# One-hot tiles with token columns in groups of two instead of four

**Profiler page.** How to read it: one execution, slowest core, us unless ns; L and a number is a source line. 1 busy time by engine, 2 the same in 40 slices (tenths; PEclk the granted TensorE clock), 3 DMA queues, 4 the chain that set the end, 5 groups by cost and what they waited for, 6 DMA issues and landing times. The chain is left out here.

```text
span 840.5 us, 25633 instructions
## 1 busy us (share of the span) xinstructions
PE 800.6 (95%) x7549; PEld 587.3 (70%) x7550; DVE 637.4 (76%) x1628; ACT 480.7 (57%) x1060; POOL 353.2 (42%) x396
## 2 busy tenths in 40 slices
PE   4999989887999999999999999999999999999994
PEld 3555554644467888777777777778777777777773
DVE  6788875388969898877777777777777777777772
ACT  2575664133645555556666666666666666666662
POOL 7000000001032323336566666666666666666642
PEclk9999999675999999999999999999999999999998
DMA  9898389998033333334444444544444544444441
GB/s 245 255 289 261 91 235 295 239 307 254 24 81 85 85 88 91 93 112 107 118 107 112 108 111 110 117 107 112 107 115 106 117 110 110 111 114 105 116 111 20
DMA packets 98724, 115.22 MB, mean 137 GB/s; under 512 B 13088, under 2 KB 71824, under 8 KB 98544
## 3 DMA queue, kind: packets, MB, share of 16 engines
q1 hardware_dynamic: 80512, 97.59, 40.9%
q0 software_dynamic: 17536, 16.91, 12.1%
q10 hardware_dynamic: 624, 0.04, 0.0%
HBM read 39.74 MB, written 27.77 MB: 80 GB/s over the span
## 5 line engine op out<-in xcount | busy, mean ns | idle before, releaser
L1781 PE MATMUL ps<-w2hl,x_ring 128*128 x1848 | 338.0, 326 | 0.0
L834 ACT ACTIVATE x_ring<-ps 128x512 f16<-128x512 f32 x462 | 250.6, 594 | 106.1 <-PE ps L1760 103.4
L1375 DVE SCALAR_TENSOR_TENSOR x_ring<-ps,x_ring 128x512 f16<-128x512 f32 x462 | 297.1, 685 | 18.1 <-ACT x_ring L834 14.9
L634 POOL DMA_INDIRECT stage<-pay_rows,row_id x146 | 142.6, 977 | 245.1 <-PE ps L1760 187.6
L1781 PEld LDWEIGHTS ps<-w2hl,x_ring 128*128 128x128 f16 x1848 | 170.6, 97 | 90.4 <-issue 0.2
L648 POOL DMA_INDIRECT out_rows<-x_ring,row_out x146 | 182.4, 1250 | 58.3 <-issue 42.5
L1785 PE MATMUL ps<-w2hl,x_ring 128*128 x1848 | 190.3, 246 | 1.0 <-DVE x_ring L1375 1.0
L1785 PEld LDWEIGHTS ps<-w2hl,x_ring 128*128 128x128 f16 x1848 | 159.4, 98 | 31.2 <-DVE x_ring L1375 1.6
L1760 PE MATMUL ps<-c,x_ring 96*128 96x128 f16 x1848 | 141.5, 219 | 0.8 <-DVE c L1368 0.8
L840 ACT ACTIVATE x_ring<-ps,scl 128x192 f32<-128x192 f32 x146 | 61.4, 420 | 116.1 <-PE ps L1785 116.1
L1760 PEld LDWEIGHTS ps<-c,x_ring 96*128 96x128 f16 x1848 | 119.8, 98 | 1.4 <-issue 1.3
(11 more groups left out here) (360 smaller groups left out, 740.4 us busy)
## 6 DMA issues: line engine op xcount, KB each, us to landing
x_ring<-a_room SPq DMA_DIRECT2D x231, 192.0 KB
out_rows<-zero SPq DMA_DIRECT2D x14, 768.0 KB, 8.4
x_ring<-in_x SPq DMA_DIRECT2D x6, 1536.0 KB, 8.7
stage<-in_moe_w SPq DMA_DIRECT2D x12, 768.0 KB, 8.9
a_room<-in_moe_w SPq DMA_DIRECT2D x8, 768.0 KB, 9.3
x_ring<-in_moe_w SPq DMA_DIRECT2D x6, 768.0 KB, 8.4
stage<-pay_rows,row_id POOLq DMA_INDIRECT x146, 2.8
out_rows<-x_ring,row_out POOLq DMA_INDIRECT x146, 2.3
```

What stands on the lines that cost most here:

```text
L634: g.indirect_dma_start(crow[:, n % CR, :], None, pay[:, :], bass.IndirectOffsetOnAxis(ap=row_id[:, n:n + 1], axis=0)).then_inc(g_in[n % CR ...
L834: a.activation(hh[:, m % 2, 4 * half:4 * half + 4, :].rearrange("p j q -> p (j q)"), ps[:, 2 + 2 * (m % 2) + half, :], ACT.Relu).then_inc( ...
L1375: last = v.scalar_tensor_tensor(hl[:, m % 2, 4 * half:4 * half + 4, :].rearrange("p j q -> p (j q)"), ps[:, 2 + 2 * (m % 2) + half, :], 0. ...
L1781: t_.matmul(ps[:, 6 + b % 2, 0:2 * D], hh[:, m % 2, j, :], w, start=k == 0 and j == 0, stop=False)
```

**Timings so far.**

| what | value |
|---|---|
| median of 3 runs | 840.88 us (840.86 to 844.58) |
| the profiled execution's own time | 842.58 us |
| its span | 840.5 us |
| TensorE (PE) matmul busy | 800.6 us, 95% |
| VectorE (DVE) busy | 637.4 us, 76% |
| ScalarE (ACT) busy | 480.7 us, 57% |
| GpSimd (POOL) busy | 353.2 us, 42% |
| mean granted TensorE clock | 0.967 |

**Reference program.**

```python
def _moe2_ref(x, w_gate, w_noise, noise, w1, w2):
    N, D = x.shape                      # 14336, 192
    E = w_gate.shape[1]                 # 8
    logits = x @ w_gate
    noise_scale = np.log1p(np.exp(x @ w_noise))
    noisy_logits = logits + noise_scale * noise
    top2 = np.argpartition(-noisy_logits, 2, axis=1)[:, :2]
    ...
    out = np.zeros((N, D), dtype=np.float32)
    for e in range(E):
        for k in range(2):
            mask = top2[:, k] == e
            if not mask.any():
                continue
            h = np.maximum(x[mask] @ w1[e], 0.0)
            out[mask] += top2_w[mask, k, None] * (h @ w2[e])
    return out.astype(np.float32)
```

**Patch.** A one-hot tile of eight token columns is stored as groups of `HH` token columns, with the row or block number outside and the token column innermost. `HH` goes from 4 to 2, so there are four groups instead of two. TensorE, which takes one token column at a time, reads every second float16 (steps of 4 bytes) instead of every fourth (8 bytes), both for weights and for the moving operand. VectorE's operands have innermost runs of two values instead of four. The helper tiles `iota_g` and `cell_of`, which hold each number `HH` times, are half as wide. All element counts of the one-hot tiles are the same.

```diff
-    HH = 4
+    HH = 2
...
-        hot1 = gates[:, 0:NB * HG].bitcast(F16).rearrange("p (s h b t) -> p s h b t", s=2, h=2, t=HH)
+        hot1 = gates[:, 0:NB * HG].bitcast(F16).rearrange("p (s h b t) -> p s h b t", s=2, h=HG // HH, t=HH)
...
-        hotR = st16[:, 0:2 * P * HG].rearrange("p (s h r t) -> p s h r t", s=2, h=2, t=HH)
-        hotB = st16[:, 2 * P * HG:2 * (P + 2 * NB) * HG].rearrange("p (s a h b t) -> p s a h b t", s=2, a=2, h=2, t=HH)
+        hotR = st16[:, 0:2 * P * HG].rearrange("p (s h r t) -> p s h r t", s=2, h=HG // HH, t=HH)
+        hotB = st16[:, 2 * P * HG:2 * (P + 2 * NB) * HG].rearrange("p (s a h b t) -> p s a h b t", s=2, a=2, h=HG // HH, t=HH)
...
                 def halves(x, n):
-                    return x.rearrange("p (h t) -> p h t", h=2).unsqueeze(2).to_broadcast([P, 2, n, HH])
+                    return x.rearrange("p (h t) -> p h t", t=HH).unsqueeze(2).to_broadcast([P, HG // HH, n, HH])
 
                 def ids(n):
-                    return iota_g[:, 0:n, :].unsqueeze(1).to_broadcast([P, 2, n, HH])
+                    return iota_g[:, 0:n, :].unsqueeze(1).to_broadcast([P, HG // HH, n, HH])
...
-                v.tensor_tensor(hot1[:, par, :, :, :], cell_of[:, :, :].unsqueeze(1).to_broadcast([P, 2, NB, HH]), halves(pos_h[:, 0, at], NB), ALU.is_equal
+                v.tensor_tensor(hot1[:, par, :, :, :], cell_of[:, :, :].unsqueeze(1).to_broadcast([P, HG // HH, NB, HH]), halves(pos_h[:, 0, at], NB), ALU.is_equal
```

More of the change, by code:

```diff
@@ L244, in soft_then_top2_moe @@
         lid, lout = (gates[:, 2 * F + (4 + i) * LB:2 * F + (5 + i) * LB] for i in range(2))
-        hot1L = gates[:, 0:LB * HG].bitcast(F16).rearrange("p (s h b t) -> p s h b t", s=2, h=2, t=HH)
-        hotBL = st16[:, 2 * P * HG:2 * (P + 2 * LB) * HG].rearrange("p (s a h b t) -> p s a h b t", s=2, a=2, h=2, t=HH)
+        hot1L = gates[:, 0:LB * HG].bitcast(F16).rearrange("p (s h b t) -> p s h b t", s=2, h=HG // HH, t=HH)
+        hotBL = st16[:, 2 * P * HG:2 * (P + 2 * LB) * HG].rearrange("p (s a h b t) -> p s a h b t", s=2, a=2, h=HG // HH, t=HH)
         lacc = [ps[:, 1, 128 + x * 128:128 + x * 128 + 2 * LB] for x in range(2)]
@@ L1316, in halves @@
                 def halves(s, n):
-                    return s.rearrange("p (h t) -> p h t", h=2).unsqueeze(2).to_broadcast([P, 2, n, HH])
+                    return s.rearrange("p (h t) -> p h t", t=HH).unsqueeze(2).to_broadcast([P, HG // HH, n, HH])
                 def ids(n):
-                    return iota_g[:, 0:n, :].unsqueeze(1).to_broadcast([P, 2, n, HH])
+                    return iota_g[:, 0:n, :].unsqueeze(1).to_broadcast([P, HG // HH, n, HH])
                 wait(dve, lhot_used, q - 1)
```

**Effect.** The edit saved 0.9% of the run time.

The kernel took 832.22 us (median of 11 runs), against 840.88 us before: a ratio of 0.991, with a 95% interval of 0.9889 to 0.9931. That is 8.7 us, or about 0.9%, faster (5.8 to 9.3 us by the interval); the forecast was 835.0 us.

The account below looks back on a forecast made before the run. The prediction took both engines as close to binding in the table stage and TensorE as always busy in the list blocks; gains of 1.5 + 4.5 = 6 us gave 835.0 us, range 831.5 to 839.5.

Parts of the forecast that it names:

- both terms: Table stage gains 1.5 us and list blocks 4.5 us, together 6 us.
- the column step of 8 bytes, not the array, sets the cost of a lookup: Table stage: a lookup keeps 250 ns at clocks 0.5 and 1.0, so its 8-byte step sets 0.9 ns a column.
- a lookup would take 116 ns at the full clock: Table stage: if 4-byte steps run at full rate, a lookup takes about 116 ns, some 235 at the low clock.
- the table stage gives 1.5 us: Table stage: VectorE then binds alone; lookups end near 235.0 instead of 236.3, given as 1.4 us, summed as 1.5.
- up to 0.6 more: Table stage: extra gain in us if VectorE now waits a little for TensorE in each round.
- VectorE would bind in the list blocks and leave 4.5 of 6.3 us: List blocks: 0.45 us per step over 14 steps is 6.3 us; VectorE may start to bind, so 4.5 counted.
- VectorE keeps its 730 ns: VectorE's compares and products keep element counts and 16-bit types, so 730 ns stays; two values are still adjacent.
- the strongest way to slower: Runs of two cost VectorE its pair rate: rounds from 2.0 to about 3.6 us, some 35 us added, 876 us.
- TensorE, at 60% of the stage, might be granted the low clock: Milder risk: TensorE, working about 60% of the table stage, gets 0.5 again and starts blocks slowly, costing 1 to 3 us.

**Why the prediction was right, and where its sizes were off.**

The main cause of the measured outcome: at the full clock TensorE took twice as long over a moving operand of float16 read by steps of 8 bytes as over one read by steps of 4. With 8 bytes a lookup, the product of a one-hot tile of weights and 278 moving columns, came every 250 ns and one of 122 columns every 112 ns; with 4 bytes they come every 127 and 60 ns. TensorE set the pace in both places: in the table stage eight lookups took 2.01 us, against 1.90 for a round of VectorE, and in the blocks that make the lists it was never idle. So the kernel went from 840.88 to 832.22 us (ratio 0.991, 0.9889 to 0.9931). Measured between the same instructions, 2.5 us were gained in the table stage and 6.1 in the list blocks. The forecast had the mechanism and took both terms too small, 1.5 and 4.5 us, so the result came in near the fast end of its range, 831.5 us.

- **That the column step of 8 bytes, not the array, sets the cost of a lookup: right, and shown.** The argument was that lookups came 250 ns apart at both granted clocks. Steps of 4 bytes confirm it at the low clock too: 225 ns there, so that the step of 8 bytes cost 25 ns at a clock of 0.50 and 123 at 1.00. With the moving tiles alone in groups of two the kernel took 830.89 us against 838.27 for the kernel before on the same chip (ratio 0.9905), which is all of the gain within the noise; with the weights alone in groups of two it took 838.8 us (ratio 0.999), which is none. With groups of eight, steps of 16 bytes, the lookups came 496 and 220 ns apart and the kernel took 883.0 us. At the full clock the cost per column is 0.45 ns at 2 bytes (from 122 columns), 0.46 to 0.49 at 4 and 0.90 to 0.92 at 8; at 16 it is 1.80, and 1.78 at the low clock. From 4 bytes on that is one rate of 8 to 9 bytes per ns and partition, skipped bytes included. Why TensorE has this rate no run shows.
- **That a lookup would take 116 ns at the full clock: nearly.** It is 127 ns, and 225 at the low clock, where the forecast had 235. Steps of 4 bytes are a little slower than unit steps: the 34 matmuls on zeros of 384 contiguous columns took 5.69 us, one 326 ns, so (5.69 - 0.326)/33 = 163 ns or 0.42 ns a column, against 0.46. On a list lookup unit steps saved another 5 ns.
- **That the table stage gives 1.5 us: too small, by a wait that the forecast left at "up to 0.6 more".** The forecast took 1.4 us from the end of the stage, where its own figures, 236.3 and 235.0, give 1.3; measured from the start of the last compare to the copy of the table it is 1.3 (3.4 us instead of 4.8, before rounding 3.43 and 4.75). The other 1.1 us came from VectorE's rounds, 24.7 us instead of 25.8 for thirteen. The forecast took VectorE's 1.98 us a round for its own work. That is an average of 1.90 us in the first three rounds and 2.01 in the rest, in which it waited for TensorE. The profile before charged VectorE with no waiting, but its timeline had the wait: 0.76 us from the first to the second operation of a round, where an operation of the same length elsewhere was followed after 0.65. After the change it is 0.64.
- **That VectorE would bind in the list blocks and leave 4.5 of 6.3 us: wrong in size; 6.1 us came.** The forecast put VectorE's work in a block at 5.1 to 5.3 us and TensorE's at 5.9 less 0.45. Even by these figures VectorE stayed below TensorE; the 1.8 us that it took off followed from no row. In the trace after, TensorE is without idle time in these blocks, and a block lasts 5.4 us. VectorE's need can be estimated from the kernel with groups of one, where VectorE binds: a block lasts 6.24 us, and its four list operations take 1.29 us more than after (0.25 + 0.53 + 0.51), so with groups of two VectorE needs about 4.95 us, some 0.45 less than TensorE. Busy time overstates it, since the records of consecutive operations overlap: 0.73 us long, 0.65 apart.
- **That VectorE keeps its 730 ns: right.** It measured 732 ns. The forecast named the loss of the pair rate as the strongest way to slower. Such a loss exists one size further down: with groups of one the second operand repeats a single value by a step of 0, the three operations took 1308, 1216 and 1307 ns, and the kernel 867.3 us. The Trainium skill, VectorE: DVE Perf Modes, section "What auto-detection actually checks", asks for 16-bit tensors with step 1 or -1 for the mode that takes two elements a cycle; both groups of two (730 ns) and groups of one (1308 ns) agree with it.
- **That TensorE, at 60% of the stage, might be granted the low clock: did not happen here, but did in two experiments.** After the change the clock rose to 1.0 at about 209 us, while the first 24 lookups ran without a gap (205.4 to 210.4 us), and stayed there when TensorE's busy share fell to 60%. With groups of eight it stayed at 0.5 for the 58 us of the stage though the records show TensorE busy all the time. It rose only during the matmuls on zeros that follow, which took 8.39 us instead of 5.69, and the way to the first list lookup was 2.2 us longer. With groups of one it stayed at 0.5 too, with eight lookups in 2.01 us and then 1.58 us of waiting for VectorE. The matmuls on zeros lost 0.4 us by it; that the way to the lists was 1.3 us longer came from a wait for VectorE in the block before them, 2.26 us instead of 0.96.
- The Trainium skill, SBUF — State Buffer, section "Door 1: The DMA port swizzle", says that SBUF has lines of 16 bytes, that two hits in a line are enough for full bandwidth, and that an access that crosses to a new line pays a penalty. By that rule steps of 8 bytes, two to a line, would have been free for TensorE, and the change would have moved nothing. The measurement differs: 0.90 ns a column at 8 bytes against 0.46 at 4. The figures from 4 to 16 bytes also fit one price of about 1.8 ns for every 16 bytes passed; steps above 16 bytes, which would tell a price per byte from one per line, were not tried.

**What to carry to other kernels.**

Where TensorE's moving operand is read with gaps, compare its spacing in a full row with that of a contiguous matmul at both granted clocks; if it doesn't change with the clock, the step in bytes is the price. For float16 at the full clock four bytes were almost free here and eight cost double; at half the clock eight cost 250 ns against 225. Choose the innermost run as short as TensorE likes and as long as VectorE needs: two float16 values gave both engines their rate here, one halved VectorE's and four halved TensorE's. Whether a second engine will bind next is better read from the distance between starts of its operations, in rounds in which it waits for nobody, than from its busy time or from an average over all rounds.

**What the hardware showed that was not expected.**

- The length of a weight load depended on the step of the moving operand as much as on its own: 97 ns with both at 4 bytes, 117 ns with weights at 4 beside moving tiles at 8, 113 ns with weights at 8 beside moving at 4, 118 ns with both at 8, 145 ns with both at 16. Between 4 and 8 bytes none of it cost time: the weights' step alone moved the kernel from 838.27 to 838.8 us, within the noise.
- A TensorE that the records show busy throughout the stage, with matmuls of 278 columns 496 ns apart, was granted 0.5 for all of it. With the same matmuls without a gap but 250 ns apart (kernel before) or 225 ns apart (kernel after), the clock rose to 1.0 at about 214 and 209 us, and in the kernel after it stayed there at a busy share of 60%. With groups of one, eight lookups in 2.01 us of every 3.59, it stayed at 0.5. So the busy share of the records alone doesn't tell which clock is granted; what does was not tried.
